# Half of the last weights' product from split operands, and the attention groups two slots sooner

## What was changed

The quarters of the last 8 of the 16 weight blocks of w_c are computed from split operands, with three fp32r matmuls in place of one float32 matmul. For this, w_last (8 tiles of 128x512) is split in steps 1 to 4 of the opening phase, two tiles a step, and the 8 weight blocks in steps 4 to 11, one a step: high parts on ScalarE, low parts on GpSimd. A raw block's buffer is free again when its low part is made, no longer when the block has been multiplied. In the steps whose quarters are split, the values product of two groups before moves behind the first two quarters. In the loop each group's scores stand two slots sooner (12 + 3g), its turn four slots behind the scores, no longer three, and its values two slots behind the turn, as before. The two new tiles m_hi and m_lo share memory with tiles that are used only later. The diff, cut to its core:

```diff
 
 def batch_schedule(g):
 
-    scores = 14 + 3 * g
-    return scores, scores + 3, scores + 5
+    scores = 12 + 3 * g
+    return scores, scores + 4, scores + 6
 
 
 REST_X_AT = {6 + SLOTS * b: [b] for b in range(B - 1)}
...
 def splits_by(i):
 
     return max(0, LEAD * (i - PRE_STEPS + 5) // 4) if i < PRE_STEPS else LEAD
+
+
+WC_SPLIT = 2 * CF - RING
+
+
+def wc_splits_by(i):
+
+    return min(RING, max(0, -(-quarters_by(i + 2) // 4) - WC_SPLIT)) if i < PRE_STEPS else RING
+
+
+def m_splits_by(i):
+
+    return min(CF, max(0, 2 * i))
 
 
 def chunks_done(i):
...
                     if n + LOAD_LEAD == SLOT_Y:
                         for i in range(TMP):
                             sp.wait_ge(stored[i], 16 * (CF // TMP))
-                    sp.wait_ge(w_lo_made, n + LOAD_LEAD - RAW + 1)
+                    sp.wait_ge(w_lo_made, splits(0, n + LOAD_LEAD - RAW))
                     load_block(PRE_BLOCKS + n + LOAD_LEAD, weight_block((n + LOAD_LEAD) % SLOTS))
 
             def store_wc(c):
...
                 pool.tensor_tensor(w_lo[:, slot, :], w_raw[:, raw_slot, :], w_hi[:, slot, :].bitcast(F32),
                                    ALU.subtract).then_inc(w_lo_made, 1)
 
+            def low_m(k):
+                pool.wait_ge(m_hi_made, k + 1)
+                pool.tensor_tensor(m_lo[:, k, :], m_raw[:, k, :], m_hi[:, k, :].bitcast(F32),
+                                   ALU.subtract).then_inc(m_lo_made, 1)
+
+            def low_wc(n):
+
+                pool.wait_ge(wc_hi_made, n + 1)
+                pool.tensor_tensor(w_lo[:, n, :], w_raw[:, (WC_SPLIT + n) % RAW, :], w_hi[:, n, :].bitcast(F32),
+                                   ALU.subtract).then_inc(wc_lo_made, 1)
+
             def low_v(b, g):
                 pool.wait_ge(v_hi_made, groups(b, g))
                 pool.tensor_tensor(v_lo[:, g % 2, :], v_raw[:, g % ATTN_RAW, :], v_hi[:, g % 2, :].bitcast(F32),
...
                         low_q(0, x)
                 if i == 2:
                     crossing_mask()
+                for k in range(m_splits_by(i - 1), m_splits_by(i)):
+                    low_m(k)
+                for n in range(wc_splits_by(i - 1), wc_splits_by(i)):
+                    low_wc(n)
                 for s in range(splits_by(i - 1), splits_by(i)):
                     low_ring(splits(0, s), s % RING, s % RAW)
 
...
             def high_first(s):
 
                 dve.wait_ge(w_landed[s % RAW], 16 * (PRE_BLOCKS // RAW + 1))
+                dve.wait_ge(block_used, PRE_BLOCKS + s - RING + 1)
                 dve.tensor_copy(w_hi[:, s, :], w_raw[:, s % RAW, :]).then_inc(w_hi_made, 1)
 
             def high_ring(n):
...
                     act.wait_ge(scored, groups(b, g - 2))
                 copy(qk_hi[:, t, 0:QCOLS + KCOLS], qk_raw[:, raw, :]).then_inc(qk_hi_made, 1)
 
+            def high_m(k):
+                act.wait_ge(m_landed[k], 16)
+                copy(m_hi[:, k, :], m_raw[:, k, :]).then_inc(m_hi_made, 1)
+
+            def high_wc(n):
+
+                raw = (WC_SPLIT + n) % RAW
+                act.wait_ge(w_landed[raw], 16 * ((WC_SPLIT + n) // RAW + 1))
+                copy(w_hi[:, n, :], w_raw[:, raw, :]).then_inc(wc_hi_made, 1)
+
             def high_v(b, g):
                 t = g % 2
                 act.wait_ge(v_landed[g % ATTN_RAW], 16 * (g // ATTN_RAW + 1) + 16 * (GROUPS // ATTN_RAW) * b)
...
                 if i < GROUPS:
                     exp(0, i)
                 first_qk(i)
+                for k in range(m_splits_by(i - 1), m_splits_by(i)):
+                    high_m(k)
+                for n in range(wc_splits_by(i - 1), wc_splits_by(i)):
+                    high_wc(n)
 
             for n in range(B * SLOTS + 2):
                 b, stage, i = ended_at(n - 1) or (None, None, None)
...
             def wc_quarter(p, k):
 
                 c, h = WC_BLOCKS[p]
-                if k == 0:
-                    pe.wait_ge(w_landed[p % RAW], 16 * (p // RAW + 1))
-                if p in (0, WC_BLOCKS.index((0, 1))):
-                    pe.wait_ge(m_landed[4 * h + k], 16)
+                first, final = h == 0 and k == 0, h == 1 and k == 3
                 if k == 0 and h == 0 and c >= BANKS:
                     pe.wait_ge(out_copied, c - BANKS + 1)
-                last = pe.matmul(unit_ps[c % BANKS][:], w_raw[:, p % RAW, k * P:(k + 1) * P], m_raw[:, 4 * h + k, :],
-                                 start=h == 0 and k == 0, stop=h == 1 and k == 3)
+                cols = slice(k * P, (k + 1) * P)
+                if p < WC_SPLIT:
+                    if k == 0:
+                        pe.wait_ge(w_landed[p % RAW], 16 * (p // RAW + 1))
+                    if p in (0, WC_BLOCKS.index((0, 1))):
+                        pe.wait_ge(m_landed[4 * h + k], 16)
+                    last = pe.matmul(unit_ps[c % BANKS][:], w_raw[:, p % RAW, cols], m_raw[:, 4 * h + k, :],
+                                     start=first, stop=final)
+                else:
+                    if k == 0:
+                        pe.wait_ge(wc_lo_made, p - WC_SPLIT + 1)
+                    if p in (WC_SPLIT, WC_SPLIT + 1):
+                        pe.wait_ge(m_lo_made, 4 * h + k + 1)
+                    for n, (w, m) in enumerate([(w_hi, m_hi), (w_hi, m_lo), (w_lo, m_hi)]):
+                        last = pe.matmul(unit_ps[c % BANKS][:], w[:, p - WC_SPLIT, cols], m[:, 4 * h + k, :],
+                                         start=first and n == 0, stop=final and n == 2)
                 if k == 3:
                     last.then_inc(block_used, 1)
 
...
                 wc_quarter(p, k)
             for i in range(PRE_STEPS):
                 quarters = WC_QUARTERS[quarters_by(i - 1):quarters_by(i)]
-                if 2 <= i:
+                split = quarters[0][0] >= WC_SPLIT
+                if 2 <= i and not split:
                     values(0, i - 2)
                 if i < GROUPS:
                     scores(0, i)
                 for p, k in quarters[:2]:
                     wc_quarter(p, k)
+                if split:
+                    values(0, i - 2)
                 if 1 <= i <= GROUPS:
                     turn(0, i - 1)
                 for p, k in quarters[2:]:
```

More of the change, by code:

```diff
@@ L180, in fused_kernel @@
         x_lo = sb("x_lo", [P, KD, S], F32R)
+        with nc.sbuf_tensor("m_hi", [P, CF, BLK], F32R) as m_hi, nc.sbuf_tensor("m_lo", [P, CF, BLK], F32R) as m_lo:
+            pass
         g_hi = sb("g_hi", [P, HF, MAIN], F32R)
@@ L217, in fused_kernel @@
         stored = [sem(f"stored{i}") for i in range(TMP)]
+        wc_hi_made, wc_lo_made = sem("wc_hi_made"), sem("wc_lo_made")
         w_hi_made, w_lo_made, block_used = sem("w_hi_made"), sem("w_lo_made"), sem("block_used")
+        m_hi_made, m_lo_made = sem("m_hi_made"), sem("m_lo_made")
         consts, late_consts = sem("consts"), sem("late_consts")
@@ L321, in load_first @@
                         continue
-                    if x >= RAW:
+                    if RAW <= x < PRE_BLOCKS:
                         sp.wait_ge(block_used, x - RAW + 1)
+                    elif x >= PRE_BLOCKS:
+                        sp.wait_ge(wc_lo_made, x - PRE_BLOCKS + 1)
                     if x < PRE_BLOCKS:
@@ L436, in _ @@
                 if n + LEAD < B * SLOTS:
-                    low_ring(n + LEAD + 1, (n + LEAD) % RING, (n + LEAD) % RAW)
+                    low_ring(splits(0, n + LEAD), (n + LEAD) % RING, (n + LEAD) % RAW)
         def x_pieces(x, e, g):
```

## The computation

```python
x = attn(q, k, v)                    # 2304 tokens x 512
g = leaky(x @ w_in) @ w_out          # 512 -> 2048 -> 512
h = (g @ w1) * (g @ w2)              # 512 -> 1024
y = (h @ w3) @ w_out2                # 1024 -> 1024 -> 512
```

## Baseline

| | |
|---|---|
| time, median of 3 (lowest to highest) | 846.87 us (846.27 to 847.24) |
| profiled execution, its own time | 846.32 us |
| its span | 844.4 us |
| TensorE matmul busy | 827.8 us, 98% |
| TensorE weight load busy | 677.6 us, 80% |
| VectorE busy | 538.5 us, 64% |
| GpSimd busy | 480.3 us, 57% |
| ScalarE busy | 349.5 us, 41% |
| chain that ended last | TensorE 84%, VectorE 9%, ScalarE 3% |
| TensorE's granted clock | full in all of the span |

### Its profile

One profiled execution on the slowest core, in us unless ns is written; L12 is line 12 of the kernel. 1 busy time (PEld: TensorE's weight loads), 2 busy tenths in 40 slices (PEclk: granted clock), 3 DMA queues, 4 the chain that ended last, 5 costly groups with the idle time before them and its releaser, 6 DMA issues.

```text
span 844.4 us, 12098 instructions
## 1 busy us (share of the span) xinstructions
PE 827.8 (98%) x4160; PEld 677.6 (80%) x4160; DVE 538.5 (64%) x964; ACT 349.5 (41%) x969; POOL 480.3 (57%) x384
## 2 busy tenths in 40 slices
PE   7999999999999999999999999999999999999998
PEld 3555887888888878888888788888888888888887
DVE  2888578768963687788735877798378831145620
ACT  3785445455632454456424444555244400022211
POOL 5654666767764658777746777777433443233310
PEclk9999999999999999999999999999999999999999
DMA  9872653554343444445344444543522222212001
GB/s 235 245 205 83 200 151 105 151 151 133 102 138 113 141 127 129 139 136 139 109 127 125 128 135 138 151 128 100 150 63 63 63 71 68 63 50 76 1 19 57
DMA packets 59004, 99.36 MB, mean 118 GB/s; under 512 B 8768, under 2 KB 19008, under 8 KB 58944
## 3 DMA queue, kind: packets, MB, share of 16 engines
q1 hardware_dynamic: 54528, 93.87, 40.1%
q10 hardware_dynamic: 4416, 4.72, 1.6%
HBM read 91.75 MB, written 6.82 MB: 117 GB/s over the span
## 4 chain that ended last, share of the span: by engine, by line
PE 84%; DVE 9%; ACT 3%; issue 2%; POOL 1%; DMA 1%; SPq 0%; ACTq 0%; DVEq 0%; POOLq 0%
PE unit_ps L886 64%; PE score_ps L909 5%; PE unit_ps L848 3%; PE o_ps L835 3%; PE o_ps L909 2%; PE turn_ps L909 2%; PE score_ps L814 2%; ACT probs L645 2%; PE turn_ps L822 2%; DVE probs L482 1%; DVE stats L485 1%; DVE probs L479 1%; DVE probs L494 1%; DVE stats L490 1%; ACT qk_hi L624 1%
## 5 line engine op out<-in xcount | busy, mean ns | idle before, releaser
L397 POOL TENSOR_TENSOR w_lo<-w_raw,w_hi 128x512 fp32r<-128x512 f32 x224 | 322.9, 1452 | 213.1 <-DVE w_hi L465 201.9
L886 PE MATMUL unit_ps<-x_hi,w_hi 128*128 128x512 f32 x512 | 200.9, 392 | 0.0
L886 PE MATMUL unit_ps<-x_lo,w_hi 128*128 128x512 f32 x512 | 200.2, 391 | 0.0
L886 PE MATMUL unit_ps<-x_hi,w_lo 128*128 128x512 f32 x512 | 199.4, 389 | 0.0
L886 PE MATMUL unit_ps<-g_hi,w_hi 128*128 128x512 f32 x384 | 151.5, 395 | 0.0
L886 PE MATMUL unit_ps<-g_lo,w_hi 128*128 128x512 f32 x384 | 150.5, 392 | 0.0
L886 PE MATMUL unit_ps<-g_hi,w_lo 128*128 128x512 f32 x384 | 149.6, 390 | 0.0
L465 DVE CAST w_hi<-w_raw 128x512 fp32r<-128x512 f32 x218 | 115.2, 542 | 36.7 <-PE unit_ps L886 14.0
L415 POOL TENSOR_TENSOR qk_hi<-qk_raw,qk_hi 128x448 fp32r<-128x448 f32 x48 | 60.3, 1257 | 111.0 <-ACT qk_hi L624 111.0
L886 PEld LDWEIGHTS unit_ps<-x_hi,w_lo 128*128 128x128 f32 x512 | 96.2, 188 | 20.7
L886 PEld LDWEIGHTS unit_ps<-x_hi,w_hi 128*128 128x128 f32 x512 | 96.3, 188 | 18.5 <-issue 0.2
(11 more groups left out here) (105 smaller groups left out, 1234.2 us busy)
## 6 DMA issues: line engine op xcount, KB each, us to landing
w_raw<-w SPq DMA_DIRECT2D x80, 256.0 KB, 2.8
qk_raw<-attn_qk SPq DMA_DIRECT2D x96, 208.0 KB, 4.0
w_raw<-w_in SPq DMA_DIRECT2D x64, 256.0 KB, 2.7
w_raw<-w_out SPq DMA_DIRECT2D x64, 256.0 KB, 2.6
w_raw<-w_c SPq DMA_DIRECT2D x32, 256.0 KB, 2.6
v_raw<-attn_v SPq DMA_DIRECT2D x48, 128.0 KB, 3.7
out_t<-tmp ACTq DMA_DIRECT2D x16, 256.0 KB, 3.1
m_raw<-w_last SPq DMA_DIRECT2D x8, 256.0 KB, 8.0
```

Of the source, the lines that this page charges most:

```text
L397: pool.tensor_tensor(w_lo[:, slot, :], w_raw[:, raw_slot, :], w_hi[:, slot, :].bitcast(F32), ALU.subtract).then_inc(w_lo_made, 1)
L886: last = pe.matmul(unit_ps[u % BANKS][:], w[:, s % RING, cols], m[:, k0 + k, 0:MAIN], start=first and k == 0 and n == 0, stop=final and k ...
```

## Expected

Where the quarters shrink, VectorE was taken to set the opening phase's step; in the loop, TensorE's turns waited for normalised probabilities. From 846.9 us, 1.5 (opening) and 3 (loop) came off: 842.4 us, range 838.5 to 847.0.

## Measured

The edit cost 7.2% of the run time.

The kernel became slower, by far more than forecast either way: 907.48 us (median of 5 runs, 907.25 to 909.37) against 846.32 us for the kernel before beside it, a ratio of 1.072 (95% interval 1.0708 to 1.0732), 61.2 us. The profiled execution has a span of 905.6 us, before 844.4; TensorE's mean granted clock fell to 0.979.

A forecast was written before the change was run, and what follows sets the result against it.

The forecast's parts named there:

- The gain: Loop: one slot more between scores and turn removes TensorE's waits for normalised probabilities, about 4.7 us on three batches' first groups.
- The price: Loop: some 1.5 us of new waits, since two more slots of the first stage share VectorE with attention.
- The 1 us: Opening phase, 30 to 40 us: the splits of w_last on busy ScalarE and GpSimd cost about 1 us of late scores.
- the 2.5 of the forecast: Opening phase: 1.5 us saved in the tail behind the last attention group, perhaps 1 us from moving the values product.
- The adverse case that was named: GpSimd and ScalarE delay opening steps two to nine by 0.7 us each, loop stalls only move: about 849 us; slower 0.12.

## Review

### Why the prediction was wrong

It forecast 842.4 us, 4.5 us faster; the kernel took 907.5 us, 61.2 us more than before.

**The main cause: the turn one slot later.** In the loop TensorE's turns (the transposes of the probabilities) waited 4.7 us for VectorE's normalisation. The prediction had one slot more between scores and turn remove this wait, at a price of some 1.5 us, for 3 us less in the loop. The gain was right: with the later turn alone TensorE's turns wait 0.9 us in all, none of it in the loop. The price failed. The later turn itself was put at nothing, and the 1.5 us stood for the earlier start; the kernel before with nothing but the turn and values moved one slot back took 905.4 us, against 847.7 us: 57.7 us. (The two moved together; no run moves one of them alone.) The prediction looked at when TensorE wants the turn and not at what then stands around it in the other engines' programs. Before, the turn stood in the same slot as the next group's scores, and ScalarE copied it ahead of that group's exponentials. One slot later the copy comes behind the exponentials and the query copy, and VectorE, in program order, waits for it (3.9 us in all before, 40.8 after, 54.9 with the later turn alone) while the next normalisation, whose exponentials are ready, stands behind it.

**The wait was turned into a collision.** The query copy that delays VectorE also releases GpSimd's subtractions, so the normalisation now runs beside them: its first step, on four elements a partition, rose from 0.32 to 0.96 us in the mean, its last from 1.02 to 1.43, 50.5 us more busy time over 48 groups in the changed kernel and 43.1 with the later turn alone. With the normalisation put ahead of the low part of the turn, and everything else as with the later turn alone, the time fell from 905.4 to 865.9 us and the first step to 0.40. So order makes 38.8 of the 57.7 us, two thirds, each time taken against the kernel before beside it. With the whole change in place the same order took the time from 907.5 to 878.4 us, half of its loss. How much of these 38.8 us is standing still and how much collision was not separated: both go with the same edit. The cause of the last 18.9 us stays open.

**TensorE lost by being fed late.** The prediction took VectorE's delays for something with slack. But a group's round through VectorE and ScalarE, 11.6 us in the mean from the masking of one group's scores to that of the next (10.2 to 13.3), had become longer than the 9.8 us of before. Over the three batches of the loop that is 58.5 us. TensorE meets it in lumps: 21.2 us in the values product, which waits for the late low part, 14.0 us where the third stage begins, and others, 55.5 us in all against 12.9. And after a stall it ran slower for a while:

```profile
198.00:200.00 2.00, 0.00 (x0) 0.00 (x0) 1.93 (x4) 0.69 (x2) 1.84 (x3) 1.00 0.25 76
200.00:202.00 2.00, 0.00 (x0) 0.00 (x0) 2.00 (x2) 0.00 (x0) 2.00 (x2) 1.00 0.00 0
202.00:204.00 2.00, 1.72 (x7) 1.49 (x7) 1.03 (x2) 0.37 (x1) 2.00 (x3) 0.67 0.55 146
204.00:206.00 2.00, 2.00 (x10) 1.90 (x10) 0.29 (x1) 0.88 (x3) 0.86 (x1) 0.50 0.49 136
206.00:208.00 2.00, 2.00 (x10) 1.68 (x9) 1.93 (x4) 0.13 (x1) 0.00 (x0) 0.98 0.67 218
```

These are stretches of the changed kernel (length, busy time and instructions of TensorE, its weight load, VectorE, ScalarE and GpSimd, then the granted clock). After a stretch of 4 us without a matmul the granted clock is 0.50, the lower of its two levels (1.2 of 2.4 GHz), then 0.98 again. Over the run the mean is 0.979, so by estimate 0.021 x 905.6 = 19.0 us of full-speed time are lost, where before the mean was 1.000. The 42.6 us of more waiting and these 19.0, less the estimated 6.7 us of matmul time saved, make 54.9 of the span's 61.2 us; the other 6.3 were not traced. The Trainium skill ("TensorE: Matmul & The Clock Gate", section "What's actually happening") says that a clock gate halves TensorE's clock when it has been idle; the trace agrees, with 0.50.

**Two slots sooner is not free.** The prediction allowed 1.5 us for the two more slots that attention shares with the first stage. The kernel before with only the sooner start took 860.6 us, 12.8 us more, and the turns waited 13.5 us in all in place of 5.6. The term was over eight times too small.

**The opening phase.** The prediction estimated 6.7 us of TensorE work less and had most of it off the path: 2.5 us of gain, less 1 us for the sixteen new splits. The 1 us was too small. The split product alone made the kernel 5.2 us slower (853.0 us). The prediction added up GpSimd's and ScalarE's busy time and missed what GpSimd does to VectorE: one normalisation step on four elements a partition took 4.69 us beside five GpSimd instructions, and TensorE's turns waited 7.7 us in this phase, before 0.9. With GpSimd's new subtractions cut to 8 columns, and ScalarE's copies and all matmuls kept, the kernel took 844.3 us, 2.7 us under the kernel before. So GpSimd's share of the splits cost 7.9 us. The opening phase then ended at 82.7 us in place of 91.3. The 2.7 us are close to the 2.5 of the forecast; whether they come from where it put them, 1.5 us at the phase's tail and 1 us from the later values product, was not tested.

**The range.** 838.5 to 847.0 us held none of this. The adverse case that was named, GpSimd and ScalarE overfull in the opening phase and the loop's stalls only moved, was priced at 849 us. Its first half was near the opening phase's loss (6.0 us), though ScalarE had no part in it that shows. Its second half allowed the loop no loss, where the loop lost 55.2 us, because each round of a group became longer.

### What to carry to other kernels

Moving a piece of work by a slot also changes its place in the order of every engine it passes through; before it is moved, walk through each engine's program at the new place and see what then stands ahead of it, above all where one engine waits in order for another. A wait of 4.7 us in three places was no reason to move 36 groups by a slot. Work given to GpSimd can be paid for by VectorE when the two run side by side, as here, so price it by VectorE's steps beside it too, not only by GpSimd's idle time.

### What the runs showed of the hardware

A VectorE operation on four elements a partition, shortest 0.16 us, took 4.69 us beside GpSimd subtractions; it did not get its turn when the one under way ended, but only after five GpSimd instructions that followed one another closely (their spans in the record are rough). The two-input normalisation went from 0.69 us alone to 1.65 beside GpSimd. The Trainium skill ("SBUF — State Buffer", section "Who interferes with whom") says that VectorE and GpSimd share a pair of ports, which an instruction holds for its whole length while the other engine's blocks; on VectorE's side this takes an instruction with two inputs in SBUF, beside a GpSimd one that reads SBUF, or one in a mode that uses both of its port pairs. The trace agrees that VectorE blocks beside GpSimd, with 0.98 us for the four-element step in the loop and 1.65 us for the two-input one; in which mode the four-element step ran, no run shows. For the 4.69 us the measurement decides, since there VectorE blocked for longer than the one instruction under way.
